# Turning x with VectorE and a trip through DRAM instead of with TensorE

**Profiler page.** One profiled execution on the slowest core, in us unless ns is written; L12 is line 12 of the kernel. 1 busy time (PEld: TensorE's weight loads), 2 busy tenths in 40 slices (PEclk: granted clock), 3 DMA queues, 4 the chain that ended last, 5 costly groups with the idle time before them and its releaser, 6 DMA issues.

```text
span 1152.0 us, 32222 instructions
## 1 busy us (share of the span) xinstructions
PE 1137.4 (99%) x13288; PEld 1056.5 (92%) x13288; DVE 900.9 (78%) x1163; ACT 771.3 (67%) x844; POOL 125.8 (11%) x80
## 2 busy tenths in 40 slices
PE   6999999999999999999999999999999999999998
PEld 5899999999999999999999999999999999999997
DVE  8878877779777788777797777977778877779744
ACT  6776776667666667766676666667666766666674
POOL 2110011110111100111101111011111011110111
PEclk9999999999999999999999999999999999999999
DMA  9301111101111011110011110111101111101000
GB/s 251 60 33 40 52 52 52 31 21 52 52 52 52 14 38 52 52 52 22 29 52 52 52 52 14 38 52 52 52 18 34 52 52 52 50 15 38 14 14 29
DMA packets 20495, 52.98 MB, mean 46 GB/s; under 512 B 2338, under 2 KB 11697, under 8 KB 20477
## 3 DMA queue, kind: packets, MB, share of 16 engines
q1 hardware_dynamic: 18373, 50.57, 13.1%
q0 software_dynamic: 1984, 1.87, 1.0%
q10 hardware_dynamic: 120, 0.28, 0.1%
HBM read 39.83 MB, written 12.58 MB: 45 GB/s over the span
## 4 chain that ended last, share of the span: by engine, by line
PE 97%; DVE 1%; ACT 1%; DMA 0%; SPq 0%; issue 0%; DVEq 0%
PE hp L801 46%; PE op L828 35%; PE op L837 16%; PE hp L724 1%; DMA x_in<-in_x 0%; ACT r L382 0%; PE hp L730 0%; DVE g_lo L620 0%; PE op L740 0%; ACT r L386 0%; PE op L746 0%; SPq L198 0%; DVE out_sb L636 0%; ACT xT L360 0%; DVE out_sums L632 0%
## 5 line engine op out<-in xcount | busy, mean ns | idle before, releaser
L828 PE MATMUL op<-wo,g_hi 64*128 64x384 f32 x4096 | 599.2, 357 | 0.3 <-DVE g_lo L620 0.2
L837 PE MATMUL op<-wo,g_lo 64*128 64x192 f32 x4096 | 528.1, 247 | 0.0
L801 PE MATMUL hp<-xT,w_hi 64*128 64x512 f32 x3072 | 485.4, 390 | 2.3 <-DVE xT L588 0.9
L382 ACT ACTIVATE r<-hp 128x1024 f32<-128x1024 f32 x256 | 257.6, 1019 | 329.2 <-PE hp L801 329.2
L837 PEld LDWEIGHTS op<-wo,g_lo 64*128 64x128 f32 x4096 | 406.2, 188 | 4.4
L828 PEld LDWEIGHTS op<-wo,g_hi 64*128 64x128 f32 x4096 | 399.4, 184 | 5.3 <-DVE g_lo L620 0.7
L620 DVE TENSOR_TENSOR g_lo<-r,g_hi 128x1024 fp32r<-128x1024 f32 x256 | 313.1, 1224 | 33.1 <-ACT g_hi L393 25.6
L801 PEld LDWEIGHTS hp<-xT,w_hi 64*128 64x128 f32 x3072 | 289.8, 184 | 48.3 <-issue 1.3
L801 PE MATMUL hp<-xT,w_lo 64*128 64x512 f32 x1536 | 309.1, 391 | 0.0
L386 ACT ACTIVATE r<-r 128x1024 f32<-128x1024 f32 x256 | 271.0, 1059 | 6.1
L548 DVE TENSOR_TENSOR tap<-x_in,w_soft 128x768 f32<-128x768 f32 x186 | 177.5, 954 | 3.2
(11 more groups left out here) (53 smaller groups left out, 273.7 us busy)
## 6 DMA issues: line engine op xcount, KB each, us to landing
x_in<-in_x SPq DMA_DIRECT2D x30, 960.0 KB, 4.9
out<-out_sb SPq DMA_DIRECT2D x31, 384.0 KB, 2.3
w_in<-in_weight_gen SPq DMA_DIRECT2D x32, 112.0 KB, 2.0
wo_raw<-in_moe_w_out SPq DMA_DIRECT2D x4, 384.0 KB, 7.3
wo_sums<-in_moe_w_out POOLq DMA_DIRECT2D x4, 384.0 KB, 6.9
w_raw<-in_moe_w_in SPq DMA_DIRECT2D x4, 256.0 KB, 5.4
x_in<-in_x SPq DMA_DIRECT2D x1, 768.0 KB, 6.0
w_raw<-in_moe_w_in SPq DMA_DIRECT2D x8, 64.0 KB, 5.1
```

Source lines behind the costliest of these rows:

```text
L382: nc.scalar.activation(r[:, b, :], hp[:, PAIR * b:PAIR * (b + 1), :], ACT.Relu).then_inc(relu_done, 1)
L801: mm = nc.tensor.matmul(hp[:, j, :], w, xt, start=start, stop=stop)
L828: nc.tensor.matmul(op[:, t, 0:2 * D], g_hi[rows[h], g % 2, j, t * P:(t + 1) * P], wo[rows[h], k, :, :].rearrange("p a d -> p (a d)"), star ...
L837: mm = nc.tensor.matmul(op[:, t, 0:D], g_lo[rows[h], g % 2, j, t * P:(t + 1) * P], wo[rows[h], k, 0, :], start=False, stop=(k == FT - 1 an ...
```

**Timings so far.**

| | us |
|---|---|
| time, median of 3 (1154.01 to 1154.38) | 1154.01 |
| the profiled execution's own time | 1154.27 |
| span of its profile | 1152.0 |
| TensorE busy | 1137.4 (99%) |
| VectorE busy | 900.9 (78%) |
| ScalarE busy | 771.3 (67%) |
| GpSimd busy | 125.8 (11%) |
| TensorE's share of the chain that ended last | 97% |

**Computes.**

```python
def _attn_ref(x, weight_gen):
    w = weight_gen - np.max(weight_gen, axis=-1, keepdims=True)
    w = np.exp(w)
    w = w / (np.sum(w, axis=-1, keepdims=True) + 1e-09)
    ...
    x_unf = x_pad[:, idx, :]          # each token and the 6 before it
    x_unf = x_unf.reshape(B, S, K, H, group)
    out = np.einsum('bshk,bskhg->bshg', w, x_unf)
    return out.reshape(B, S, D)

def _moe_ref(x, w_in, w_out, s, b):
    h = x @ w_in
    r = np.maximum(h, 0.0)
    g = s * (r * r) + b
    return g @ w_out
```

**Patch.**

- Steps 0, 1 and 2 are turned by TensorE as before. From step 3 on VectorE transposes the sums in blocks of 32 x 32 into `x_blocks`, and makes the high and the low part there, in SBUF (`parts_of_x`).
- `bounce` writes the parts to a DRAM tensor with four DMAs and reads them back with three into `xT1s` and `xT2s`, which now have two buffers. TensorE waits on those loads.
- The tokens of a tile of the output now come in another order, so from step 3 on a step is stored with four DMAs of 32 partitions each (pieces of 768 bytes). Steps 0 to 2 are stored by token, also with four. The last step's two halves are stored with four DMAs each, two of the eight issued by ScalarE's queue.
- VectorE does the first two taps of step i + 2 at the end of step i; taps 2 to 6 of step i + 1 and the turn stand in step i, around the split of the first pairs of g. The softmax of the weights moves with them.
- The outputs of step 0 are made by VectorE straight from PSUM. GpSimd's sums of the other steps now wait for taps and run later.
- `first_taps`, `r`, `out_sums`, `out_sb`, `x_blocks` and `attn_a` share one scratch tensor. The hardware loops of TensorE now hold two steps instead of one.

```diff
@@ -55,6 +58,8 @@
     x_rows = x.rearrange("b (q t) d -> (b q) (t d)", t=TOK)
     w_rows = weight_gen.rearrange("b (q t) h k -> (b q) (t h k)", t=TOK)
     out_rows = out.rearrange("(p t) d -> p (t d)", t=TOK)
+    quarter_rows = out_rows.rearrange("(q i) c -> i q c", i=Q)
+    last_quarter_rows = quarter_rows[:, :, (STEPS - 1) * STEP * D:STEPS * STEP * D]
     w_out_tiles = moe_w_out.rearrange("(f p) d -> p f d", p=P)
     s_row = moe_s.rearrange("(a n) -> a n", a=1)
     b_row = moe_b.rearrange("(a n) -> a n", a=1)
...
         scaled_sum = sb("scaled_sum", [P, D])
         acc = sb("acc", [P, STEP, D])
-        attn_a = sb("attn_a", [P, STEP, P])
         attn_b = sb("attn_b", [P, STEP, D2])
-        xT1 = sb("xT1", [P, 2, N], F32R)
-        xT2 = sb("xT2", [P, 2, N], F32R)
-
-
-        r = sb("r", [P, 2, PAIR * N])
+        x_parts = sb("x_parts", [P, 2, BLOCKS, STEP, Q], F32R)
+        xT1s = sb("xT1s", [P, 2, 2, N], F32R)
...
+        x_bounce = nc.dram_tensor("x_bounce", [2 * D, N], F32, kind="Internal")
+
+
...
-        out_sb = sb("out_sb", [P, STEP, D])
+        scratch = sb("scratch", [P, 2 * PAIR * N + STEP * (4 * D + P)])
+        first_taps = scratch[:, 0:K * STEP * D].rearrange("p (k t d) -> p k t d", k=K, t=STEP)
+        used = 2 * PAIR * N
+        r = scratch[:, 0:used].rearrange("p (b n) -> p b n", b=2)
+        out_sums = scratch[:, used:used + STEP * 2 * D].rearrange("p (t d) -> p t d", t=STEP)
+        used += STEP * 2 * D
+        out_sb = scratch[:, used:used + STEP * D].rearrange("p (t d) -> p t d", t=STEP)
+        used += STEP * D
+        x_blocks = scratch[:, used:used + STEP * D].rearrange("p (t f i) -> p t f i", t=STEP, i=Q)
+        used += STEP * D
+        attn_a = scratch[:, used:used + STEP * P].rearrange("p (t d) -> p t d", t=STEP)
 
 
         hp = ctx.enter_context(nc.psum_tensor("hp", [P, GROUP, N], F32))
...
-            def store_last():
-                last_rows = out_rows[:, (STEPS - 1) * STEP * row:STEPS * STEP * row].rearrange("p (t d) -> p t d", t=STEP)
-                for n in range(2):
-                    sp.wait_ge(last_output_ready, n + 1)
-                    sp.dma_start(last_rows[:, n * PAIR:(n + 1) * PAIR, :], out_sb[:, n * PAIR:(n + 1) * PAIR, :]).then_inc(last_stored, FETCH)
+                for t in range(STEP):
+                    sp.dma_start(quarter_rows[:, :, bass.ds(i * (STEP * row) + t * row, row)],
+                                 out_sb[t * Q:(t + 1) * Q, :, :]).then_inc(out_stored, FETCH)
+
+            def bounce(n, parity):
+
+
+                sp.wait_ge(x_parts_ready, n - BY_PE + 1)
+                for q in range(P // Q):
+                    sp.dma_start(x_bounce[:, q * P:(q + 1) * P].rearrange("(b j) c -> j b c", j=Q),
+                                 x_parts[q * Q:(q + 1) * Q, :, :, :, :].rearrange("j a f t i -> j (a f) (t i)").bitcast(F32)
+                                 ).then_inc(x_bounced, FETCH)
+                sp.wait_ge(x_bounced, (P // Q) * FETCH * (n - BY_PE + 1))
+                by_part = x_bounce[:, :].rearrange("(a d) c -> d a c", a=2)
+                sp.dma_start(xT1s[:, parity, :, :].bitcast(F32), by_part[0:P, :, :]).then_inc(xT1_loaded[parity], FETCH)
+                for h in range(2):
+                    sp.dma_start(xT2s[h * D2:(h + 1) * D2, parity, :, :].bitcast(F32), by_part[P:D, :, :]).then_inc(xT2_loaded[parity], FETCH)
+            def store_last(n, t):
+                sp.wait_ge(last_output_ready, n + 1)
+                sp.dma_start(last_quarter_rows[:, n * PAIR:(n + 1) * PAIR, t * row:(t + 1) * row],
+                             out_sb[t * Q:(t + 1) * Q, n * PAIR:(n + 1) * PAIR, :]).then_inc(last_stored, FETCH)
 
...
+            with sp.Fori(0, (STEPS - 8) // 2) as j:
+                loads(2 * j + 4, 0)
+                bounce(2 * j + 5, 1)
+                store(2 * j + 3)
+                loads(2 * j + 5, 1)
+                bounce(2 * j + 6, 0)
+                store(2 * j + 4)
...
 
-            def add_sums(i, first=False):
-
-                if first:
-                    pool.wait_ge(bias_ready, 1)
-                pool.wait_ge(out_sums_ready, i + 1)
-                pool.wait_ge(g_lo_ready, (i + 1) * PAIRS + PAIRS - 2)
+            def add_sums(i, last=False):
+
+                pool.wait_ge(out_sums_ready, i)
+                if last:
+                    pool.wait_ge(g_lo_ready, (i + 1) * PAIRS + PAIRS - 2)
+                else:
+                    pool.wait_ge(tap_ready, K * (i + 3) + 2)
                 nc.gpsimd.tensor_tensor(out_sums[:, :, 0:D], out_sums[:, :, 0:D], out_sums[:, :, D:2 * D],
                                         ALU.add).then_inc(out_added, 1)
-                if not first:
-                    pool.wait_ge(out_stored, FETCH * i)
-                pool.wait_ge(out_added, i + 1)
+                pool.wait_ge(out_stored, STEP * FETCH * i)
...
 
-            add_sums(0, first=True)
-            with pool.Fori(1, STEPS - 1) as i:
+            pool.wait_ge(bias_ready, 1)
+            with pool.Fori(1, STEPS - 3) as i:
                 add_sums(i)
+            for i in range(STEPS - 3, STEPS - 1):
+                add_sums(i, last=True)
...
-            def step(i, second=False, last=False):
+            def step(i, second=False, third=False, weights=True, last=False):
                 square(i - 1, PAIRS - 1)
-                if not last:
-                    exp_weights(i + 1)
+                if second:
+                    exp_weights(2)
                 for q in range(PAIRS - 2):
                     relu(i, q)
                     square(i, q)
                     if q % 2 == 0:
                         hi_of_g(i, q)
-                    if q == 1:
-                        evacuate(i - 1, second)
+                    if q == 1 and not second:
+                        evacuate(i - 1)
+                    if q % 2 == 1 and third and q < 4:
+                        hi_of_odd_g(q, i)
+                    if q == 4 and weights:
+                        exp_weights(i + 2)
                 relu(i, PAIRS - 2)
                 if last:
                     square(i, PAIRS - 2)
@@ -458,8 +524,9 @@
                     return
                 relu(i, PAIRS - 1)
                 square(i, PAIRS - 2)
-                hi_of_attn_a(i + 1)
-                hi_of_attn_b(i + 1)
+                if second:
+                    hi_of_attn_a(2)
+                    hi_of_attn_b(2)
                 hi_of_g(i, PAIRS - 2)
 
...
-            def add_tap(i, k):
+                    add_tap(i, K - 1, by_pe)
+
+            def add_tap(i, k, by_pe):
                 dve.wait_ge(tap_ready, K * i + k + 1)
                 if k > 1:
                     dve.wait_ge(sum_ready, sums_before(i) + k - 1)
-                if k < K - 1:
+                if k < K - 1 or not by_pe:
                     nc.vector.tensor_tensor(acc[:, :, :], acc[:, :, :], tap[:, k % 2, :, :], ALU.add).then_inc(sum_ready, 1)
                 else:
                     dve.wait_ge(t_ready, 2 * i)
                     nc.vector.tensor_tensor(attn_a[:, :, :], acc[:, :, 0:P], tap[:, k % 2, :, 0:P], ALU.add)
                     nc.vector.tensor_tensor(attn_b[:, :, :], acc[:, :, P:D], tap[:, k % 2, :, P:D],
                                             ALU.add).then_inc(sum_ready, 1)
+
+            def parts_of_x(n, first=False):
+                dve.wait_ge(sum_ready, (K - 1) * n)
+                if not first:
+                    dve.wait_ge(x_parts_ready, n - BY_PE)
+                nc.vector.transpose(x_blocks[:, :, :, :].rearrange("p t f i -> p (t f i)"),
+                                    acc[:, :, :].rearrange("p t d -> p (t d)")).then_inc(x_blocks_ready, 1)
+                dve.wait_ge(x_blocks_ready, n - BY_PE + 1)
+                if not first:
+                    dve.wait_ge(x_bounced, (P // Q) * FETCH * (n - BY_PE))
+                by_block = x_blocks[:, :, :, :].rearrange("p t f i -> p f t i")
+                nc.vector.tensor_copy(x_parts[:, 0, :, :, :], by_block).then_inc(x_high_ready, 1)
+                dve.wait_ge(x_high_ready, n - BY_PE + 1)
+                nc.vector.tensor_tensor(x_parts[:, 1, :, :, :], by_block, x_parts[:, 0, :, :, :].bitcast(F32),
+                                        ALU.subtract).then_inc(x_parts_ready, 1)
 
...
+            def first_output():
+                dve.wait_ge(g_used, NG)
+                nc.vector.scalar_tensor_tensor(out=out_sums[:, :, 0:D], in0=op[:, :, 0:D], scalar=s_col[:, 0:1],
+                                               in1=bias[:, :].unsqueeze(1).to_broadcast([P, STEP, D]),
+                                               op0=ALU.mult, op1=ALU.add).then_inc(first_part_ready, 1)
+                dve.wait_ge(first_part_ready, 1)
+                nc.vector.scalar_tensor_tensor(out=out_sb[:, :, :], in0=op[:, :, D:2 * D], scalar=s_col[:, 0:1],
+                                               in1=out_sums[:, :, 0:D], op0=ALU.mult, op1=ALU.add).then_inc(out_ready, 1)
+
```

(220 more changed lines are left out.)

6 lines of the change are left out of this document (4 added, 2 removed).

**Forecast.** TensorE, busy 99% of the span at full clock, was taken to bound the kernel: 1154.0 - 11.6 (transposes) + 2.5 (2 us waits, 0.5 us stores) = 1144.9 us; predicted 1144.8 us, 8 times in 10 between 1141.0 and 1151.0 us.

**After the run.** The kernel now needs 0.56% less time.

| | us |
|---|---|
| after, median of 5 (1147.16 to 1148.42) | 1147.78 |
| before, beside it, median of 5 (1154.01 to 1154.85) | 1154.19 |
| ratio, 95% interval | 0.9944 (0.9929 to 0.9958) |
| span of the profile after | 1145.7 |

The account below looks back on a forecast made before the run.

Parts of the forecast that it names:

- 0.40 us of transposes: TensorE, 29 of 32 steps: transposes cost 0.40 us a step (9.12 against 8.72 us), so 11.6 us come off.
- The room in the steady step: VectorE's split of pair 3 of g: room before the matmul shrinks from 2.0 to some 1 us, no steady wait.
- VectorE's turn: VectorE, each turned step: block transpose, copy and subtraction add about 0.95 + 0.52 + 0.95 = 2.4 us.
- wait of 5 us a step: VectorE, steady step: its wait of about 5 us for ScalarE's high part of x is dropped.
- the trip through DRAM: Turned x on its way through DRAM: it has over 10 us, enough.
- the size of the waits in steps 1 and 2: Steps 1 and 2: VectorE has step 0's outputs and a first tap more; TensorE waits 2 us.
- The last stores: End of the kernel: four issues per last store add 0.5 us.
- The rival of the forecast: TensorE's two-step loop, twice the code, fetched anew each turn; 0.6 us in 29 steps gives 1162 us; slower: chance 0.11.

**Why the direction was right and the gain too small.**

**The main cause: TensorE bounds every steady step, and the change takes 0.40 us of transposes from each of 29.** The forecast took this from two intervals between first products, 8.72 us and 9.12 us, and it held: all intervals from step 3 on are 8.72 us, a step takes 34.88 instead of 35.28 us. With all turning left out of the old kernel from step 3 on, the time is 1142.01 us against 1154.22, and its steady intervals are 8.72 us as well: the changed kernel reaches the steady step of a kernel that doesn't turn x at all. Putting the transposes alone back into the changed kernel gave 9.12 us again in every step that nothing else disturbed.

**The room in the steady step** was estimated at 1 us for the split of pair 3 of g, behind taps and turn. It is 0.3 us ahead of the second product and 0.8 us ahead of the tile that reads it. VectorE's turn was priced at 2.4 us and measures 2.5 us. VectorE was to drop its wait of 5 us a step for ScalarE's high part of x; it did, but it now waits for ScalarE before the splits of g instead (190.2 us in all against 33.1), which in the steady steps costs TensorE nothing. For the trip through DRAM the forecast had over 10 us; the parts are ready at 526.1 us, the last read is issued at 532.5 us and lands 4.6 us later, at 537.1, and the first product starts at 542.6: the trip takes 11 us, and 5.5 are left. The doubled DMA traffic never appears among TensorE's steady waits.

**The step that failed is the size of the waits in steps 1 and 2**: 2 us were forecast, 4.2 measured. The forecast summed VectorE's own work (the outputs of step 0, a first tap more). That can explain the smaller part, 0.2 + 0.6 us in step 1: there TensorE's matmuls start right behind VectorE's splits of g (split ended at 63.15 us, matmul at 63.20; 72.47 and 72.53). No run took that work away, so this share is read from the timeline alone. The larger part is in waits between ScalarE and VectorE in the hand-made order of these two steps, which the forecast didn't follow. ScalarE stood 3.8 us on the exponentials of step 3, in front of a relu that frees a bank for TensorE: with the weights shifted ahead of two taps the interval fell by 1.4 us. And VectorE stood 2.0 us on a rounding that ScalarE did behind an evacuation, then had 2.5 us of turn before the split that TensorE wanted: with VectorE rounding that pair itself, TensorE's interval fell by 1.3 us, although VectorE had more to do. With the turn put behind the split instead, the 2.0 us went and 1.5 came back in the two intervals behind, where TensorE waited for the x out of DRAM.

**The last stores** were forecast at 0.5 us and cost 1.0 us. Four pieces per half mean six issues in a row on SyncE, the last done 1.5 us after the last output instead of 0.4; with one DMA per half again, 0.9 us came back. That is its price and no gain to be had, as one DMA per half leaves the tokens of the last step in another order.

Together: 29 x 0.40 = 11.6 us won, 4.2 + 1.0 us given back, and 0.2 us ahead of the first product, that is 6.2 us; the spans differ by 6.3 and the medians by 6.4 us. The 0.2 us can't be laid to the change: in four variants of the changed kernel, with nothing edited there, TensorE's first product starts 0.4 to 0.5 us earlier than in the changed kernel itself, and in a fifth 0.9 us later. Against the forecast of 1144.8 us (its sum gives 1144.9) the miss is 3.0 us: 2.2 in steps 1 and 2, 0.5 in the stores, 0.2 at the start. With the weights shifted earlier, VectorE rounding its own pair and the last step stored by one DMA per half, the kernel took 1143.24 us, 1.2 us above the old kernel without any turning; in the profile 0.8 us of waits in step 1 and 0.7 in step 2 are left.

**The rival of the forecast, a loop fetched anew at each turn,** did not come true: no code was fetched between 240 and 1000 us. It was close, though. With the transposes back, 52 instructions more in TensorE's loop of 1648, code was fetched in every pass, TensorE stood still for 2.8 to 3.4 us at each return, and the kernel took 1225.79 us.

Open is whether the changed kernel's granted clock falls behind TensorE's wait of 1.78 us in step 2 in some executions. It did so in the one run with only the weights shifted earlier, and 1.6 us were lost. The changed kernel's own profile, at a mean clock of 0.999, doesn't show it; two of its five runs had 0.998 and spans of 1146.4 and 1146.7 us, the others 0.999 and 1145.4 to 1146.0 us.

**What to carry to other kernels.**

When an engine's work is taken off the engine that bounds every step, read the gain from the intervals of that engine, and then look for the give-back where the loop isn't steady: follow each hand-over in the first steps, on every engine in order, because a wait of a second engine in front of work that the bounding one needs costs as much as too much work. A queue that issues several DMAs in a row behind the last output adds its issues to the end (six in 2.7 us here), so count them when a new order of the output splits the last store. And before a hardware loop is doubled, compare its instructions with those of a loop that is known to run without a new fetch.

**What the runs showed of the hardware.**

- TensorE ran a loop of 1648 instructions 14 times with no code fetched between 240 and 1000 us, and one of 1700 with 9 packets of 16 KB in each pass and a stop of 2.8 to 3.4 us at each return. Where between them the limit lies, and whether the loop's place in memory matters, was not tried.
- A wait of 1.78 us of TensorE lowered the granted clock to 0.5 (1.2 GHz) for about 3 us in one profile and left it at 1.00 in another, with the same order of instructions around it; 1.6 us were lost where it fell. After a stop of 3.3 us it also fell to 0.5, and the product behind took 5.98 instead of 4.16 us.
- VectorE's transpose of 128 x 768 float32 in blocks of 32 x 32 took 0.98 us, about as long as an addition of that size (0.95 us).
